# Scaling the exponents of the first nine heads on VectorE, the other heads' reciprocals through DRAM, and the experts one step sooner

## The diff under test

- `ALONE` goes from 11 to 10: the first hooks come one step sooner.
- Heads 0 to 8 (`LATE` is 9): DVE makes the reciprocals and multiplies the exponents by them ahead of their turning on PE; the outputs are then only copied. Heads 9 to 31 keep the way through DRAM. Both halves of the turned exponents of the early heads are copied by ACT.
- `RAW` goes from 4 to 12: the heads 4 to 11 aren't split. Their scores are plain float32 matmuls of 64 rows, which use the lower or upper 64 partitions by turns, and q and k are always loaded to 128 partitions.
- Before step `ALONE` POOL makes both parts of the weight chunks. The chunks' schedule over the steps is another.
- Three buffers of exponents in place of two, the shares of the experts made in step `ALONE` in place of step 1, and PE turns the exponents of an early head after it has multiplied the head before by v.

```diff
-SLOTS = [(0, 1), (2, 3), (4,)]
+SLOTS = [(0, 2), (1, 3), (4,)]
+BANK_OF = {u: b for b, units in enumerate(SLOTS) for u in units}
-ALONE = HEADS + 3
+ALONE = HEADS + 2
+LATE = ALONE - 1
-GROUP_STEPS += [[min(HEADS * r + 7 + k, STEPS - 2) for k in range(KT)] for r in range(1, BESIDE + 1)]
+GROUP_STEPS += [[HEADS * r + 6 + k for k in range(KT)] for r in range(1, BESIDE + 1)]
-for _j, _n in enumerate([0, 1, 2, 1, 2, 1, 2, 1, 2, 2, 2, 4, 4, 4, 4]):
+for _j, _n in enumerate([0, 2, 2, 2, 2, 2, 2, 2, 0, 0, 4, 4, 5, 5]):
-RAW = 4
+RAW = ALONE + 2
+PBUFS = 3
...
-            if ALONE <= j < STEPS:
+            if ALONE <= j < ALONE + BESIDE * HEADS:
...
-            rows = DH if n < RAW else P
-            eng.dma_start(qk_raw[n % QKBUFS][0:rows, :], qk[n:n + 1, 0:rows, :].rearrange("a d s -> (a d) s"))\
+            eng.dma_start(qk_raw[n % QKBUFS][:, :], qk[n:n + 1, :, :].rearrange("a d s -> (a d) s"))\
...
+            def weights_hi(c):
+                s = c % STAGES
+                _, two, cols = chunk_place(c)
+                pool.wait_ge(zero_set, 1)
+                pool.wait_ge(stage_in[s], (c // STAGES + 1) * 16)
+                pool.tensor_tensor((w2_hi if two else w1_hi)[:, cols], stage[s][:, :],
+                                   zero[:, 0:1].to_broadcast([P, CHUNK]), ALU.add).then_inc(stage_hi[s], 1)
...
                 for c in FIRST_CHUNKS.get(j, ()):
+                    if j < ALONE:
+                        weights_hi(c)
                     weights_lo(c)
...
             def transposed(n):
-                act.wait_ge(pt_ready[0], n + 1)
-                need(act, o_ready[1], n)
-                act.activation(pt[:, 0:BANKC], pt_bank[0][:, :], ACT.Copy).then_inc(pt_done[0], 1)
+                for b in range(1 if late(n) else 2):
+                    act.wait_ge(pt_ready[b], n + 1)
+                    need(act, o_ready[1], n)
+                    act.activation(pt[:, b * BANKC:(b + 1) * BANKC], pt_bank[b][:, :], ACT.Copy).then_inc(pt_done[b], 1)
...
+                    last = dve.tensor_tensor(dst, src, by, ALU.mult) if late(n) else dve.tensor_copy(dst, src)
...
+            def scale(n):
+
+                dve.wait_ge(inv_done, n + 1)
+                for u in range(UNITS):
+                    row = probs[n % PBUFS][0:ROWS[u], PCOL[u]:PCOL[u + 1]]
+                    dve.tensor_scalar(row, row, inv[n % 2][0:ROWS[u], u:u + 1], None, ALU.mult).then_inc(scaled[u], 1)
...
             for j in range(STEPS):
                 if live(j):
                     add_bias(j, 2)
-                if live(j - 2):
+                if late(j - 2):
                     keep_inv(j - 2)
+                if live(j - 1) and not late(j - 1):
+                    reciprocals(j - 1)
+                    scale(j - 1)
...
-                if j == 1:
+                if j == ALONE:
                     make_shares()
...
                 hook(j, 0, piece)
+                if live(j - 2) and not late(j - 2):
+                    outputs(j - 2)
...
+            def whole_scores(n, banks):
+                raw = qk_raw[n % QKBUFS]
+                pe.wait_ge(qk_in[n % QKBUFS], (n // QKBUFS + 1) * 16)
+                for b in banks:
+                    need(pe, scores_read[b], n)
+                for u in sorted(chain(*(SLOTS[b] for b in banks))):
+                    b = BANK_OF[u]
+                    at, half = SLOTS[b].index(u) * SPAN, slice(b % 2 * DH, (b % 2 + 1) * DH)
+                    q0, k0, keys = u * P, max(u - 1, 0) * P, COL1[u] - COL0[u]
+                    last = pe.matmul(s_bank(n, b)[0:ROWS[u], at:at + keys], raw[half, q0:q0 + ROWS[u]],
+                                     raw[half, SEQ + k0:SEQ + k0 + keys], start=True, stop=True)
...
-                if live(j - 1):
+
+                if j >= ALONE and live(j - 1):
                     transposes(j - 1)
                 if live(j - 2):
                     attend(j - 2, 0)
...
+                if j < ALONE and live(j - 1):
+                    transposes(j - 1)
+                if late(j - 1):
                     turn_inv(j - 1)
```

## The computation

```python
# attention: B, H, S, D = 4, 8, 576, 64; window 128
scores = scale * np.matmul(q, k.transpose(0, 1, 3, 2))
mask = (rel >= 0) & (rel < window)
scores = np.where(mask, scores + bias[None], -1000000000.0)
scores = scores - np.max(scores, axis=-1, keepdims=True)
attn = np.exp(scores)
attn = attn / (np.sum(attn, axis=-1, keepdims=True) + 1e-09)
attn_out = np.matmul(attn, v)
x = np.ascontiguousarray(attn_out.transpose(0, 2, 1, 3)).reshape(B * S, H * D)
# experts: x (2304, 512), w1 (4, 512, 1024), w2 (4, 1024, 512)
p = domain_probs / (domain_probs.sum(-1, keepdims=True) + 1e-09)
for e in range(E):
    h = np.maximum(x @ w1[e], 0.0)
    out += p[:, e:e + 1] * (h @ w2[e])
```

## The kernel as it stood

| what | value |
|---|---|
| time, median of 3 runs (lowest to highest) | 911.07 us (910.43 to 920.65) |
| the profiled execution: its time, its span | 910.36 us, 908.5 us |
| PE matmul busy | 887.5 us (98%) |
| PE weight load busy | 795.0 us (88%) |
| DVE busy | 519.4 us (57%) |
| ACT busy | 369.1 us (41%) |
| POOL busy | 172.7 us (19%) |
| chain that ended last | PE 83%; DVE 5%; DMA 5%; issue 2%; POOL 2% |

### Its profile

One profiled execution on the slowest core, in us unless ns is written; L12 is line 12 of the kernel. 1 busy time (PEld: TensorE's weight loads), 2 busy tenths in 40 slices (PEclk: granted clock), 3 DMA queues, 4 the chain that ended last, 5 costly groups with the idle time before them and its releaser, 6 DMA issues.

```text
span 908.5 us, 14245 instructions
## 1 busy us (share of the span) xinstructions
PE 887.5 (98%) x5048; PEld 795.0 (88%) x5048; DVE 519.4 (57%) x1284; ACT 369.1 (41%) x996; POOL 172.7 (19%) x181
## 2 busy tenths in 40 slices
PE   8779999999999999999999999999999999999998
PEld 6669889889899889889899799898898898998986
DVE  6997787776453465725627737437268266363331
ACT  6676555555143234504317326134065162241320
POOL 4576533331042200000007200000052200000000
PEclk9889999999999999999999999999999999999999
DMA  7567553451322025221341441321242423303111
GB/s 215 164 205 228 154 196 121 132 170 43 103 64 70 36 82 162 78 92 64 93 138 48 131 147 47 124 85 59 87 135 94 145 86 105 105 9 119 47 35 70
DMA packets 55638, 97.39 MB, mean 107 GB/s; under 512 B 6256, under 2 KB 26896, under 8 KB 55568
## 3 DMA queue, kind: packets, MB, share of 16 engines
q1 hardware_dynamic: 51536, 79.96, 27.7%
q10 hardware_dynamic: 4032, 16.52, 5.6%
HBM read 72.78 MB, written 23.67 MB: 106 GB/s over the span
## 4 chain that ended last, share of the span: by engine, by line
PE 83%; DVE 5%; DMA 5%; issue 2%; POOL 2%; SPq 1%; ACT 1%; DVEq 0%
PE bank L1137 31%; PE bank L1119 19%; PE bank L1072 11%; PE bank L1081 11%; PE bank L1054 3%; DMA stage<-w 3%; PE bank L1039 3%; PE bank L1022 3%; POOL wc_lo L561 2%; DMA acc_dram<-acc 1%; PE bank L1018 1%; DVE probs L851 1%; DMA inv_bc<-inv_dram 1%; PE bank L1062 1%; DVE x L893 0%
## 5 line engine op out<-in xcount | busy, mean ns | idle before, releaser
L1119 PE MATMUL bank<-xc_hi,wc_hi 128*128 128x384 f32 x504 | 169.7, 337 | 0.8 <-DVE snap L789 0.3
L1137 PE MATMUL bank<-w_hi,hs_hi 128*128 128x512 f32 x432 | 168.3, 390 | 1.1 <-DVE hs_lo L795 1.1
L1119 PE MATMUL bank<-xc_lo,wc_hi 128*128 128x384 f32 x504 | 168.6, 334 | 0.0
L1119 PE MATMUL bank<-xc_hi,wc_lo 128*128 128x384 f32 x504 | 168.5, 334 | 0.0
L1137 PE MATMUL bank<-w_hi,hs_lo 128*128 128x512 f32 x432 | 168.4, 390 | 0.0
L1137 PE MATMUL bank<-w_lo,hs_hi 128*128 128x512 f32 x432 | 168.3, 390 | 0.0
L625 ACT ACTIVATE snap<-bank 128x384 f32<-128x384 f32 x108 | 52.9, 490 | 229.0 <-PE bank L1119 228.7
L803 DVE SCALAR_TENSOR_TENSOR acc<-bank,share,acc 128x512 f32<-128x512 f32 x54 | 40.5, 750 | 139.3 <-PE bank L1137 139.3
L561 POOL TENSOR_TENSOR wc_lo<-stage,wc_hi 128x256 fp32r<-128x256 f32 x36 | 28.2, 810 | 430.3 <-DVE w_sums L752 430.3
L1119 PEld LDWEIGHTS bank<-xc_hi,wc_hi 128*128 128x128 f32 x504 | 94.6, 188 | 4.7 <-ACT snap L625 2.2
L795 DVE SCALAR_TENSOR_TENSOR hs_lo<-snap,hs_hi 128x384 fp32r<-128x384 f32 x108 | 63.6, 589 | 60.3 <-ACT hs_hi L635 58.6
(11 more groups left out here) (89 smaller groups left out, 1458.4 us busy)
## 6 DMA issues: line engine op xcount, KB each, us to landing
stage<-w SPq DMA_DIRECT2D x128, 128.0 KB, 2.5
qk_raw<-qk ACTq DMA_DIRECT2D x28, 576.0 KB, 4.4
acc_dram<-acc SPq DMA_DIRECT2D x54, 256.0 KB, 2.0
acc<-acc_dram SPq DMA_DIRECT2D x54, 256.0 KB, 2.8
xs<-x_dram SPq DMA_DIRECT2D x16, 768.0 KB, 4.9
v_raw<-va SPq DMA_DIRECT2D x32, 160.0 KB, 3.8
inv_bc<-inv_dram SPq DMA_DIRECT2D x32, 144.0 KB, 3.1
x_dram<-x SPq DMA_DIRECT2D x4, 1152.0 KB, 5.9
```

What stands on the lines that cost most here:

```text
L1119: last = pe.matmul(ps[:, 0:GROUP], wt[:, w], xt[:, at], start=first and k == 0 and m == 0, stop=k == HALF_K - 1 and m == 2, skip_group_che ...
L1137: last = pe.matmul(y_later[t % 2][:, :], ht[:, h], wt[:, f * DM:(f + 1) * DM], start=at == 0 and m == 0, stop=at == FT - 1 and m == 2)
```

## Timing with the edit

Faster: a run takes 0.59% less time than it did.

| | kernel before | changed kernel |
|---|---|---|
| time, median (lowest to highest), 20 runs each | 910.99 us (908.15 to 920.65) | 909.81 us (901.26 to 912.32) |
| ratio of times, 95% interval | | 0.9941 (0.9916 to 0.9966) |
| profiled execution: time, span | 910.36, 908.5 us | 909.26, 907.5 us |
| first hidden matmul of the first expert | 72.8 us | 56.9 us |

The change is faster, by about half a per cent in this set. A second set on another occasion had 10 runs of the changed kernel, median 908.59 us, beside 25 of the kernel before, 913.03 us: ratio 0.9977 (0.994 to 1.0014), which alone does not rule out that nothing was gained. The two medians of the first set differ by only 1.2 us. The kernel before scatters more: 5 of its 20 runs and 10 of the 25 took 916 to 922 us, while none of the changed kernel's 30 took more than 912.3, and no trace shows why.

What follows compares the result with a forecast made beforehand. The prediction held that PE sets the end from the first hidden matmul on and waits for DVE ahead of it; 10.5 - 3.4 - 0.5 = 6.6 us net, so 911 becomes 904.5 us, between 899.5 and 909.5.

Steps and rivals of the forecast that it cites:

- Faster by under 2%: Whole kernel: the time was forecast to stay within 2% of before, chance 0.95; faster by over 2% had 0.03.
- DVE bounds the steps, and they fall to about 5.5 us: Steps where attention runs alone: DVE sets their length, 5.96 us before and about 5.5 after, ScalarE close behind.
- 1.0 for scaling: DVE's work in each attention step: five added scalings cost some 1.0 us a head.
- 0.5 to 0.8 us of waits for GpSimd: Added to each attention step for DVE waiting on GpSimd, which now has four weight operations a step.
- The first hidden matmul comes near 62 us, 10 to 11 us sooner: End of attention alone: from about 17.5 us, seven steps of 5.5 us and 6 us of the eighth.
- One more head beside costs 3.4 us: Beside the experts: one more head's step lasts 7.56 us, 4.20 of it hidden matmuls, so 3.4 us of PE.
- 0.5 us for chunks that come later and five at a time: Taken off the gain, 0.5 us, for weight chunks that come later and five at a time.

## Review

### Why the forecast of a small gain held, and where its terms were off

**The outcome and its cause.** The kernel became faster by about half a per cent (ratio 0.9941, 0.9916 to 0.9966; a second set gave 0.9977, 0.994 to 1.0014). The cause is the stretch in which attention runs alone: its steps fell from 6.0 to 4.4 us and one of them moved beside the experts, so the first hidden matmul, the first of the experts' work, starts at 56.9 us in place of 72.8. It takes two parts of the change together. With the splitting of q and k put back for heads 4 to 11, the kernel took 918.7 us against 908.6 on the same chip; the scaling on DVE (VectorE) then costs 665 ns an operation and not 341, and DVE is busy 34.2 of 35 us. With all reciprocals sent through DRAM and no scaling it took 917.2 us: DVE (busy 24.4 of 35 us) and PE (TensorE) wait for that round trip, and PE runs at 1.2 GHz for 58% of that window. The other parts of the change (the scores by turns on both halves of the partitions, the third buffer, both parts of the weight chunks on GpSimd, the new order on PE) were not taken out one by one. Of the 15.9 us won, 1 to 5 reach the end.

**The clock, which the forecast left out.** In the kernel before PE ran at 1.2 GHz for 17 us of the last 35 before its first hidden matmul (38.4 to 45.3, 55.5 to 62.2 and 69.2 to 72.8 us), where the nine matmuls that turn a head's exponents took 2.13 us and not 1.21, and the chain of work that ended last went through them. The changed kernel had the full 2.4 GHz from 17.0 us on until its first hidden matmul. Some of the 15.9 us, 5 at most by an estimate from such rows, is this. No run separates it from the rest.

**The direction and the size.** Forecast were 904.5 us, between 899.5 and 909.5. The median is 909.8 us, 0.3 us above that range; by the ratio of 0.9941 it is 905.7 us on the 911.07 of before. Faster by under 2% was right. That the ratio lies so near the forecast is partly luck: in two traces of the changed kernel the start was won by some 5 us more than forecast, and 9 to 11 us more than forecast were given back behind it.

**"DVE bounds the steps, and they fall to about 5.5 us."** The engine was right: DVE is busy 4.59 of 4.70 us. The size was wrong: the steps took 4.4 us on the mean. The 5.5 was not the sum of its own terms: 5.96 us less 0.78, 0.68 and 0.28 for the k cast and the two copies, plus 1.0 for scaling and 0.5 to 0.8 for waits, is 5.7 to 6.0. Nor was the 6 us before all DVE's, as told above. The forecast added those 0.5 to 0.8 us of waits for GpSimd, since GpSimd had four weight operations a step. But these are 2.8 us of a 4.5 us step, and the long splits of q and k (1.4 us each) are gone. The addition of the sums, which I had read as a gauge of that wait, fell from 0.64 to 0.19 us, and the scaling of a head took 1.4 us once the first chunks were through, where 1.0 was forecast. The gauge can mislead, though: with the splits put back the addition also took only 0.20 us, while the scaling took 3.0 us a head. The Trainium skill, SBUF — State Buffer, "Who interferes with whom", says that a copy, a cast or a tensor_scalar on DVE can contend with GpSimd for a shared pair of ports when it runs in a mode that uses both of DVE's ports, and that whoever issues first has the pair for the whole instruction. The traces agree: the same five scalings took 1.3 us beside an idle GpSimd and 3.0 us beside a full one.

**"The first hidden matmul comes near 62 us, 10 to 11 us sooner."** It came at 56.9, 15.9 us sooner, by three errors that partly cancel. The fourth step began later than forecast (its scores at 21.7 us, not 17.5): in the first steps GpSimd works through six chunks at once, and the scaling of a head takes 2.6 to 2.8 us there, while PE stands at 1.2 GHz from 10.2 to 17.0 us and its ten score matmuls take 2.9 us and not 1.6. Which of the two costs more was not tried. The seven steps from there took 30.8 us (4.4 each) and not 38.5. And from the start of the step after them to the first hidden matmul it was 4.3 us and not 6.

**"One more head beside costs 3.4 us."** Right: one more of the 32 heads now runs beside the first expert, and between the starts of its third and fourth group of hidden units the gain falls from 9.7 to 6.3 us.

**"0.5 us for chunks that come later and five at a time."** This term failed, and it hid the one above. The first group of hidden units took 67.2 us (66.2 in a second execution) against 61.1 before, so 5.1 to 6.1 us went there and not 0.5, and the chunks were not the reason: spread over the steps before, they left the group at 66.5 us. What I had not counted is that the first step with an expert's part now holds four things at once: the experts' shares, the first splits of q and k, the first hidden units and the first reciprocals' way through DRAM. The shares' nine small operations took 4.7 us there, and PE waited 2.7 us. Moved two steps ahead, where GpSimd has nothing to do, they took 1.6 us and that wait went, but then PE waited 2.1 us for the reciprocals; the group took 64.9 us, only 1.3 less, and the time did not fall (910.6 us). So a second wait lies behind the first, and taking away one shows the other. What makes up the rest of the group's 64.9 against 61.1 us was not found.

**What was not counted at all.** 1.3 us between the fourth and fifth group, of them 1.0 of waiting for the low part of an x tile on DVE. I put this down to the last step of attention, which no longer has an expert's part beside it; no run tests it. And 2.8 to 4.0 us in the later experts, in which the change touches nothing. PE waits 3 us there for ACT, which waits for weight chunks to land; one landed 6.35 us after its issue and in one execution a stretch at 1.2 GHz followed, 1.7 us more. It was seen in both executions of the changed kernel, and in those with one thing altered such waits came to 0.8 us (all reciprocals through DRAM), 1.4, 2.0, 2.9 and 4.3; before they were 0.3. Whether it belongs to the change or to the execution stays open: one trace of the kernel before is too few.

### What to carry to other kernels

A small VectorE operation whose mean time is several times its shortest is a sign of GpSimd beside it (0.64 us on the mean here, 0.15 at its shortest). That it is short is no sign of the contrary: here it took 0.20 us in a kernel whose scalings took twice their time. When a change took the long GpSimd operations away, moving work to VectorE was cheap; beside them it was not. Two changes that gain nothing alone (with the rest of the change in place, scaling with the splits kept and no splits with the round trip kept each ended above the kernel before) can gain together, so test them apart before judging either. The first step of a new stage is where one-off work piles up, and taking away the longest wait there showed the next one. And where TensorE waits, the granted clock of the stage belongs in the forecast.

### What the runs showed of the hardware that was not expected

Plain float32 score matmuls of 64 rows got faster when they used the lower and upper partitions by turns. The first row is of the kernel before, the second of the changed one, both at full clock, ten such instructions of one head each:

```profile
13.44 2.25 PE L1018 MATMUL bank<-qk_raw 64*128 64x128 f32 x10 [0.76 <-DVE neg_max L851]
```

```profile
26.47 1.60 PE L1059 MATMUL bank<-qk_raw 64*128 64x128 f32 x10 [0.96 <-DVE neg_max L878]
```

The time fell from 2.25 to 1.60 us, nearly the 1.53 us that the split form's ten took in the kernel before (17.98 to 19.51 us). The Trainium skill, TensorEngine Tiling (Array Packing), "Key Properties", says that different tiles can execute matmuls in parallel. The rows fit that; as the change also puts the units into other banks, they do not prove it.

A small store can take long beside other transfers: 2.5 KB landed in 1.75 us early in the kernel before, with the DMA engines 17% busy, and in 7.28 us in the burst from 65 us on, with them 85% busy, in the kernel with the shares made in step 1. And the clock is no fixed property of a kernel: after the same wait of 2.7 us it fell to 1.2 GHz for 3.4 us in one execution of the changed kernel and stayed at 2.4 in another.
